# Maximum tiles one unit sooner, their rows ahead of weight loads, and eleven buffers for expert units

**Profile.** One profiled execution on the slowest core, in us unless ns is written; L12 is line 12 of the kernel. 1 busy time (PEld: TensorE's weight loads), 2 busy tenths in 40 slices (PEclk: granted clock), 3 DMA queues, 4 the chain that ended last, 5 costly groups with the idle time before them and its releaser, 6 DMA issues.

```text
span 648.4 us, 8492 instructions
## 1 busy us (share of the span) xinstructions
PE 584.7 (90%) x2893; PEld 391.9 (60%) x2893; DVE 460.3 (71%) x788; ACT 354.4 (55%) x644; POOL 190.8 (29%) x140
## 2 busy tenths in 40 slices
PE   3668899989898989899999999999999999978974
PEld 1345555546464645544788887888888888853311
DVE  4556567656766656576899999999999999953103
ACT  5225466646666655575766666666666666631202
POOL 8535486848585849550000000000000000000000
PEclk9999799979999989899999999999999999998988
DMA  7788677876868483236277777675556755595985
GB/s 158 204 187 276 172 229 197 250 177 192 234 200 228 158 220 132 77 131 259 97 288 289 285 289 289 241 256 195 191 191 224 293 194 194 191 326 200 386 315 194
DMA packets 74986, 142.79 MB, mean 220 GB/s; under 512 B 31840, under 2 KB 42176, under 8 KB 68800
## 3 DMA queue, kind: packets, MB, share of 16 engines
q1 hardware_dynamic: 71640, 141.43, 66.6%
q10 hardware_dynamic: 3304, 0.83, 0.7%
HBM read 101.81 MB, written 19.92 MB: 188 GB/s over the span
## 4 chain that ended last, share of the span: by engine, by line
PE 53%; DVE 16%; POOL 9%; issue 7%; DMA 5%; SPq 4%; ACT 4%; DVEq 0%; POOLq 0%; ACTq 0%
PE bank L789 13%; PE bank L776 13%; PE bank L1057 7%; PE bank L1071 6%; POOL psm L923 5%; PE bank L1034 4%; DMA ops<-mrow 3%; POOL ops L947 3%; PE bank L457 2%; DVE hd L732 2%; DVE gh L729 2%; DVE hd L735 2%; DVE gl L738 2%; DVE hw L712 2%; DMA wec<-in_moe_w_dram 2%
## 5 line engine op out<-in xcount | busy, mean ns | idle before, releaser
L1306 DVE TENSOR_REDUCE pmax<-bank 128x1 f32<-128x384 f32 x192 | 103.5, 553 | 71.3 <-PE bank L1034 71.0
L776 PE MATMUL bank<-xhl,wr 128*128 128x512 f32 x576 | 138.5, 390 | 0.0
L1153 ACT ACTIVATE pr<-bank 128x384 f32<-128x384 f32 x192 | 91.2, 495 | 70.1 <-PE bank L1057 67.1
L1057 PE MATMUL bank<-ops 128*128 128x384 f32 x384 | 111.3, 376 | 16.4 <-DMA ops<-mrow 16.4
L776 PEld LDWEIGHTS bank<-xhl,wr 128*128 128x128 f32 x576 | 107.9, 188 | 23.7 <-DMA wr<-w_kept_dram 0.7
L789 PE MATMUL bank<-wr,gh 128*128 128x512 f32 x384 | 118.4, 389 | 0.0
L923 POOL TENSOR_TENSOR psm<-pr,psm 128x768 f32<-128x768 f32 x56 | 102.3, 1826 | 23.6 <-ACT pr L1153 21.9
L1057 PEld LDWEIGHTS bank<-ops 128*128 128x128 f32 x384 | 67.1, 198 | 48.9 <-DMA ops<-mrow 21.9
L1071 PE MATMUL bank<-pr,vn 128*64 128x384 f32 x384 | 86.4, 530 | 0.0
L789 PEld LDWEIGHTS bank<-wr,gh 128*128 128x128 f32 x384 | 72.1, 188 | 14.9
L789 PE MATMUL bank<-wr,gl 128*128 128x512 f32 x192 | 75.2, 391 | 4.2 <-DVE gl L738 2.9
(11 more groups left out here) (156 smaller groups left out, 673.7 us busy)
## 6 DMA issues: line engine op xcount, KB each, us to landing
wr<-w_kept_dram SPq DMA_DIRECT2D x48, 1024.0 KB, 4.8
w_kept_dram<-wsplit SPq DMA_DIRECT2D x32, 512.0 KB, 4.5
wea<-in_moe_w_dram SPq DMA_DIRECT2D x32, 512.0 KB, 6.1
wec<-in_moe_w_dram SPq DMA_DIRECT2D x20, 512.0 KB, 6.7
ops<-hi SPq DMA_DIRECT2D x48, 192.0 KB, 4.2
wraw<-in_moe_w_in_dram SPq DMA_DIRECT2D x16, 256.0 KB, 5.2
wraw<-in_moe_w_out_dram SPq DMA_DIRECT2D x16, 256.0 KB, 5.5
web<-in_moe_w_dram SPq DMA_DIRECT2D x8, 512.0 KB, 7.0
```

The costliest lines, as they stand in the source:

```text
L776: last = pe.matmul(hbank[n % HB][:, :], wr[:, n % WR, 0, w_, kd * P:(kd + 1) * P], xhl[:, c, x_, kd, :], start=(i_ == 0), stop=(i_ == len( ...
L1057: last = pe.matmul(dst, ops[:, i % OPR, head, kk, kt * P:(kt + 1) * P], ops[:, i % OPR, head, qq, h * HALF:(h + 1) * HALF], start=(kk == K ...
L1153: act.activation(pr[:, n % PR, head, :], sbank[e % SR][:, 0:HALF], ACT.Exp, scale=SCALE).then_inc(exp_done, 1)
L1306: dve.tensor_reduce(pmax[:, half, rest // 2, rest % 2:rest % 2 + 1], mbank[n % 2][:, 0:HALF], AX.X, ALU.max).then_inc(mx_taken, 1)
```

**Starting point.**

| what | before |
|---|---|
| median of 3 runs (us) | 645.97 (645.65 to 651.95) |
| profiled execution, its own time / its span (us) | 650.24 / 648.4 |
| PE, DVE, ACT, POOL busy (share of the span) | 90%, 71%, 55%, 29% |
| DMA | 142.79 MB, mean 220 GB/s |

**Reference program.**

```python
# attention: 2 x 8 heads, 768 tokens, head size 64, 16 centroids per head
mask = q_assign[:, :, :, None] == k_assign[:, :, None, :]   # nearest centroid, by cosine
scores = scale * np.matmul(q, k.transpose(0, 1, 3, 2))
scores = np.where(mask, scores, -1000000000.0)
scores = scores - np.max(scores, axis=-1, keepdims=True)
attn = np.exp(scores)
attn = attn / (np.sum(attn, axis=-1, keepdims=True) + 1e-09)
attn_out = np.matmul(attn, v)
# feed-forward: x is 1536 x 512, w_in 512 x 2048, w_out 2048 x 512
h = x @ w_in
P = a[0] + a[1] * h + a[2] * h2 + a[3] * h3
Q = 1.0 + np.abs(b[0]) * np.abs(h) + np.abs(b[1]) * h2
x = (P / (Q + 1e-06)) @ w_out
# soft mixture: 8 experts of 4 slots, w1 8 x 512 x 1024, w2 8 x 1024 x 512
logits = x @ phi
d = softmax of logits over tokens;  slot_input = d.T @ x
h = np.maximum(slot_input[e] @ w1[e], 0.0);  slot_out[e] = h @ w2[e]
c = softmax of logits over slots;   out = c @ slot_out
```

**Change tried.** The maximum tiles of the next pair start at unit 2 in place of 3 (in the first stage, three tiles a unit go on to unit 7), and with them the rows of maxima. SyncE sends the row of the second half ahead of the raw weight loads and of the V load. Expert units get an eleventh buffer, `wex`, in the place of `x`, loaded when the slot sums are done; `hrel`, `hT` and `cT` move to make room, and so the `combination_transposed` calls now stand behind units 5 to 7. The picking of slots by matmul is a function of its own, and its first half is put ahead of the last expert unit.

```diff
     NWEB = 2
-    NRING = NEARLY + NCK + NWEB + 1
+    NRING = NEARLY + NCK + NWEB + 2
     LAST = 4 * NG * 2 - 1
...
         xs.close()
-        hrel = sb("hrel", [P, NG, F2])
-        hT = sb("hT", [P, NG, KF2, P])
-        cT = sb("cT", [3 * SLOTS, NTILE, P], F32R)
-        beside = sb("beside", [P, KD * B * S - NG * F2 - NG * KF2 * P - NTILE * P])
+        wex = sb("wex", [P, KD * F2])
+        hrel0 = sb("hrel0", [P, F2])
+        hT0 = sb("hT0", [P, KF2, P])
+        assert KD * F2 + F2 + KF2 * P == KD * B * S
         phi_sb = sb("phi_sb", [P, KD, SLOTS])
...
         web = sb("web", [P, NWEB, KD * F2])
-        wec = sb("wec", [P, NCK, KD * F2])
+        wec = [sb("wec0", [P, KD * F2])]
+        mid = ExitStack()
+        wec.append(sb("wec1", [P, KD * F2], F32, mid))
+        mid.close()
+        hrel1 = sb("hrel1", [P, F2])
+        hT1 = sb("hT1", [P, KF2, P])
+        cT = sb("cT", [3 * SLOTS, NTILE, P], F32R)
+        beside = sb("beside", [P, KD * F2 - F2 - KF2 * P - NTILE * P])
+        wec.append(sb("wec2", [P, KD * F2]))
+        assert NCK == 3
+        hrel, hT = (hrel0, hrel1), (hT0, hT1)
         assert KD * F2 == 2 * KD * TOK
...
         s3 = sb("s3", [3 * SLOTS, DM], F32R)
-        so = hrel[:, 0, :].rearrange("p (g n) -> p g n", n=DM)
+        so = wec[2][:, 0:NG * DM].rearrange("p (g n) -> p g n", n=DM)
         cex = lgT[:, :].rearrange("p (t c s) -> p t c s", c=NCH, s=SLOTS)
...
-        OFF = 3
+        OFF = 2
...
                 return [(0, NHM + 3 * u + j) for j in range(3)]
-            if s == 0 and u < 6:
+            if s == 0 and u < 8:
                 return [(1, 3 * (u - 4) + j) for j in range(3)]
...
                 return 0, 1
-            if 0 <= s < NP - 1 and u == 9:
+            if 0 <= s < NP - 1 and u == OFF + 6:
                 return s + 1, 0
...
             if b_ < NEARLY + NCK:
-                return wec[:, b_ - NEARLY, :]
+                return wec[b_ - NEARLY][:, :]
             if b_ < NEARLY + NCK + NWEB:
                 return web[:, b_ - NEARLY - NCK, :]
-            return wet[:, :]
+            return wet[:, :] if b_ == NEARLY + NCK + NWEB else wex[:, :]
...
             sp.wait_ge(lg_ready, 1)
+            load_ew(sp, NRING - 2)
+            sp.wait_ge(si_ready, 1)
             load_ew(sp, NRING - 1)
...
                 for c in range(NCH):
-                    last = pe.transpose(bank[5 + i_ % 2][0:96, c * P:(c + 1) * P], c3[:, i_, c, :].bitcast(F32), ident[:, :])
+                    last = pe.transpose(bank[6 - i_ % 2][0:96, c * P:(c + 1) * P], c3[:, i_, c, :].bitcast(F32), ident[:, :])
                 last.then_inc(cT_ready, 1)
...
                         last = pe.transpose(bank[3 + half][:, f * P:(f + 1) * P],
-                                            hrel[:, g, (4 * half + f) * P:(4 * half + f + 1) * P], ident[:, :])
+                                            hrel[g][:, (4 * half + f) * P:(4 * half + f + 1) * P], ident[:, :])
                     last.then_inc(hT_ready, 1)
                     pe.wait_ge(hT_set, 2 * (g + 1))
+                    pe.wait_ge(cT_set, 2 + g)
                 if L < LAST:
...
                         pe.wait_ge(last_in[j], 16)
-                    last = pe.matmul(bank[5 + g][32 * j:32 * j + 32, :], hT[:, g, 2 * c4 + f, 32 * j:32 * j + 32],
+                    last = pe.matmul(bank[5 + g][32 * j:32 * j + 32, :], hT[g][:, 2 * c4 + f, 32 * j:32 * j + 32],
                                      w[:, j, f, :], start=(c4 == 0 and f == 0), stop=(c4 == 3 and f == 1))
-            layer1(0)
-            layer1(1)
-            combination_transposed(0)
-            layer1(2)
-            combination_transposed(1)
-            layer1(3)
-            layer1(4)
+            def pick_slots(g):
+
+                pe.wait_ge(so_set, g + 1)
+                return pe.matmul(bank[7][0:96, :], pick[:, g, :, :], so[:, g, :], start=(g == 0), stop=(g == NG - 1))
+
+            for L in range(5):
+                layer1(L)
             turn(0)
             layer1(5)
+            combination_transposed(0)
+            layer1(6)
+            combination_transposed(1)
+            layer1(7)
             combination_transposed(2)
-            layer1(6)
-            layer1(7)
-            pe.wait_ge(cT_set, TH)
             layer2(8)
             turn(1)
-            for L in range(9, LAST + 1):
+            for L in range(9, LAST):
                 layer2(L)
-            for g in range(NG):
-                pe.wait_ge(so_set, g + 1)
-                last = pe.matmul(bank[7][0:96, :], pick[:, g, :, :], so[:, g, :], start=(g == 0), stop=(g == NG - 1))
+            pick_slots(0)
+            layer2(LAST)
+            last = pick_slots(1)
             last.then_inc(sf_ready, 1)
...
                 for n1 in range(N1):
-                    act.activation(hrel[:, g, n1 * DM:(n1 + 1) * DM], H1[g][n1][:, :], ACT.Relu).then_inc(h1_set, 1)
+                    act.activation(hrel[g][:, n1 * DM:(n1 + 1) * DM], H1[g][n1][:, :], ACT.Relu).then_inc(h1_set, 1)
                 act.copy(cT[:, i_ * NCH:(i_ + 1) * NCH, :],
-                         bank[5 + i_ % 2][0:96, :].rearrange("p (c n) -> p c n", n=P)).then_inc(cT_set, 1)
-
+                         bank[6 - i_ % 2][0:96, :].rearrange("p (c n) -> p c n", n=P)).then_inc(cT_set, 1)
+
+            relu(0)
             combination_out(0)
             combination_out(1)
-            relu(0)
+            relu(1)
             combination_out(2)
-            relu(1)
             for g in range(NG):
...
                     dve.wait_ge(hT_ready, 2 * g + half + 1)
-                    dve.tensor_copy(hT[:, g, 4 * half:4 * half + 4, :].rearrange("p f n -> p (f n)"), bank[3 + half][:, :]).then_inc(hT_set, 1)
+                    dve.tensor_copy(hT[g][:, 4 * half:4 * half + 4, :].rearrange("p f n -> p (f n)"), bank[3 + half][:, :]).then_inc(hT_set, 1)
             dve.wait_ge(sf_ready, 1)
...
                             keep_split(sp, e)
-                        if WS * (s + 1) < NHALF:
-                            for e in range(WS * (s + 1), WS * (s + 2)):
-                                load_raw(sp, e)
+                    if s >= 1:
+                        send_m(sp, s, 1)
+                    if s >= 0 and WS * (s + 1) < NHALF:
+                        for e in range(WS * (s + 1), WS * (s + 2)):
+                            load_raw(sp, e)
                     if i is not None and i >= 1 and i + 2 < NP:
                         load_v(i + 2)
-                    if s >= 1:
-                        send_m(sp, s, 1)
                     if r is not None:
```

**Forecast.** TensorE was taken to bound each attention stage, and transfers of the last six expert units to set the end. Gains of 9.5 us in attention and 4.1 us in the mixture summed to 13.6 us, so 632.4 us, range 627 to 640.

**After the run.** New time over old: 0.966, so faster.

| | before | after |
|---|---|---|
| median (us) | 648.96 (645.65 to 654.89, 4 runs) | 627.11 (625.62 to 630.11, 4 runs) |
| ratio of the times, 95% interval | | 0.966 (0.957 to 0.975) |
| profiled execution, its own time / its span (us) | 650.24 / 648.4 | 625.62 / 623.8 |
| mean granted clock over the span | 0.975 | 0.962 |

What follows compares the result with a forecast made beforehand.

Steps and rivals of the forecast that it cites:

- The step that failed is the net of attention: Attention: fewer TensorE waits for rows of maxima, less what the freed time meets, counted as 9.5 us net.
- the 12.1 us of waits outside the first stage: Attention: of TensorE's 16.4 us of waits for rows of maxima, all but the first stage's 4.3 us can go.
- some slow matmuls: Attention, behind the 2.4 us wait: the clock row shows 0.7, so some slow matmuls should go too; no size given.
- a collision with the exponentials, the GpSimd sums and later raw weights: Attention: freed time meets the chain of exponentials and GpSimd sums and later raw weights; 12.1 us becomes 9.5 us net.
- The rival: Attention: late raw weights delay ScalarE's copies and exponentials, 2.5 us in seven stages, about 650 us; slower by over 1%: 0.03.
- the queue held them: Attention: maxima taken well before, row held in SyncE's queue; it should go out 3 to 4 us earlier.
- The eleventh buffer: Mixture's tail: the last six expert units' transfers move 4.35 us forward, and 4.1 us reach the end.
- The halved picking: Mixture's tail: brings almost nothing, as the first half already ran beside the copy of the second.
- The first stage: Attention: its 4.3 us wait is for a row sent by ScalarE, which the change leaves, so no gain there.

**Why the prediction was wrong, and where it was right.**

The prediction said faster, in the right two places and with half of the cause right, and it was too small: 13.6 us, 9.5 in attention and 4.1 in the mixture, so 632.4 us in a range from 627 to 640. Measured were 627.11 us against 648.96 us for the kernel before, a ratio of 0.966 (0.957 to 0.975). On the base of 645.97 us that the prediction started from, that ratio is 623.9 us, below the range; 627.11 us itself lies at the range's low end only because the kernel before was slower in this comparison.

**The main cause** of the outcome is the order of SyncE's queue in attention. The row of negative maxima for the second half of the queries, 1.5 KB a piece, stood behind four raw weight loads of 256 KB and a V load. With this order changed alone the kernel took 632.65 us against 650.35 us before (ratio 0.971, 0.966 to 0.976), 18 to 19 of the 22 us.

**The step that failed is the net of attention.** The prediction took the 12.1 us of waits outside the first stage, said that "some slow matmuls" would go too without giving them a size, and took 2.6 us off for a collision with the exponentials, the GpSimd sums and later raw weights: 9.5 us net. The traces show 20.4 us, of which stages 1 to 6 (of 0 to 7) gave 19.8 us. There TensorE's waits for the row fell from 11.5 us to nothing, its busy time from 182.3 to 176.0 us, and short waits of 0.3 and 0.5 us, 2.0 us in all, went too. So the waits were sized nearly rightly (those of the first and the last stage grew, by 1.2 us together). The main error is the slow matmuls, which the sum put at nothing: the three stages with a granted clock of 0.90, 0.95 and 0.94 lost 5.9 of the 6.3 us of busy time. The rest of the error is the 2.6 us charged for a collision and the 2.0 us of short waits. The clock term could have been sized from the trace of before: those stages were 35.60, 34.22 and 30.85 us long, and a clock that is the share 0.10, 0.05 and 0.06 short of full gives an estimate of 3.6 + 1.7 + 1.9 = 7.1 us, somewhat more than the 5.9 us that went.

That the clock loss belongs to the waits was shown by putting the old order back in two stages of the changed kernel only, in one run: those two went from 29.7 to 35.2 and 35.1 us, 2.4 and 2.3 us by the wait and 3.0 and 3.1 us by matmuls at a lower clock, and the other full stages stayed at 29.7 us. In a window of 4 us behind the wait of 2.4 us the granted clock was 0.50, the 1.2 GHz level. The Trainium skill says on the page "TensorE: Matmul & The Clock Gate", section "What's actually happening", that "the default state is throttled, and activity releases the throttle"; the trace agrees, the clock came back while the engine ran on without a gap.

**The collision that was charged did not come.** The raw weights are issued later (5.4 us after the start of the stores, 123.60 - 118.20, against 2.9 us before, 122.86 - 119.95), and no full stage shows TensorE idle: 29.73 us busy of 29.73. The rival, copies of raw weights holding back the exponentials to 650 us, did not occur either.

**Why the row was late: half right.** The prediction said that the maxima were taken well before, that the queue held them, and that the row's issue would come 3 to 4 us sooner. It came 3.9 us sooner (3.33 in place of 7.26 us after the stores), but not for that reason, and the issue time is not what hurt. Before, in stage 2, the last maxima were reduced by 122.59, but the copy of the row, behind TensorE's transpose, ended at 126.07 and its issue began at 127.21, so the queue held it for 1.1 us. With the order changed alone it was issued 6.14 us after the stores, 1.1 us sooner, and all the waits in the full stages were gone, of which the largest was 2.4 us; the other 2.8 us of the 3.9 came by the unit, and bought little. With the old order and a quarter of the bytes in the raw loads, the row was issued at 6.88 us after the stores, almost as late as before, and the waits in the full stages were gone as well (3.4 us were left, nearly all in the first and the last stage); the kernel took 629.74 us against 651.55 us (ratio 0.975, 0.963 to 0.987). So the row was late since 1 MB of raw weights went ahead of it through the same DMA engines: in the 3 us from its issue they were busy throughout before (share 1.06) and nearly idle with the order changed (0.12). The Trainium skill, "DMA: Bandwidth & Descriptors", section "Queues, rings and completion order", says that each DMA engine takes the descriptors of a ring in order. The profile of before agrees: behind the loads the row of 1.5 KB took 5.89 us from issue to landing.

**The maxima one unit sooner**, alone, changed nothing (ratio 1.001, 0.997 to 1.006): the row was ready sooner and still behind the loads, and the waits for it were 15.2 in place of 16.4 us. On top of the right order this part takes off five waits of 0.3 us and makes a full stage 29.74 in place of 30.13 us, some 2 us by the traces, too little for the timing to show. The prediction had not priced it apart.

**The mixture was right.** The eleventh buffer was said to move the last six units' transfers 4.35 us forward, with 4.1 us reaching the end. Between the copy of the slot sums and the end the traces have 4.15 us less, and 4.3 us less where the mixture's parts were run without the attention parts (that kernel's ratio was 0.987, 0.979 to 0.995). The last wait for a transfer ended 4.07 us sooner. The halved picking was said to bring almost nothing; from the last expert product to the final products it is 3.26 us (609.40 to 612.66) in place of 3.46 us (633.84 to 637.30).

**The first stage** was left out of the sum rightly: its row goes by ScalarE's queue, its wait was 4.3 us before and 4.7 us after, and its clock 0.90 in both.

**What to carry to other kernels.**

A small transfer that the bottleneck waits for should be issued ahead of large ones that nobody needs yet, and making its data ready sooner is worth nothing while it stands behind them. Ask not only when it is issued but how many bytes it has to follow: here 1.1 us at the issue went with up to 2.4 us of a wait. When a wait of a busy TensorE is to be removed, look at the granted clock of the stretch behind it and put the slow matmuls in the sum: here waits of 2.3 and 2.4 us cost 5.4 and 5.5 us where the clock fell. And when a collision is only feared and no row has a price for it, give it a chance in the range and not a term in the sum.

**What the runs showed of the hardware that was not expected.**

- The same wait does not always bring the clock down. In the run with the maxima one unit sooner and the old order, stage 3 had a wait of 2.3 us and a clock of 1.00 over its 32.11 us, and stage 5 a wait of 2.2 us and a clock of 0.90 over 34.97 us. What decides between them was not found. It may be why the kernel before scattered from 643.7 to 655.5 us over 13 runs, and the changed one only from 625.6 to 630.1 us over 4 runs; that link was not tested.
- A mean granted clock can fall while the kernel gets faster: 0.975 before, 0.962 after. The low clock after is in the first 54 us (0.78 against 1.00), where TensorE waits for the set-up, and that part ended 1.2 us sooner all the same. It is hardly the change's doing: with the old queue order and the maxima one unit sooner that part had 0.81.
- Equal loads differ in what they cost SyncE to issue: the four raw loads of 256 KB in stage 2 took 1.20, 1.34, 0.50 and 0.68 us before and 0.42, 0.61, 1.65 and 0.51 us after. What decides it was not tested.
